# Reordering the middle of an expert block (transposes of h inside both products), and one piece of weight splitting moved from ScalarE to GpSimd

## What was changed

TensorE transposes the first half of h before the last three products of the second half of h, and the second half of h after the first four products of the second layer of weights. ScalarE's list and VectorE's are put in a matching order (`positive` is the Relu, `h_high` the high part of hT; the high part of the next xT comes before the second `h_high`). `logits_2` comes one step later. In layer 2 GpSimd copies the first w2 chunk of the next block (128x768, its high part) after the gather, before the index copy of the scatter, and ScalarE makes only chunk 1 there.

```diff
--- before.py
+++ after.py
@@ -230,6 +230,7 @@
         w1_lo = [sem(f"w1_lo{m}") for m in range(2)]
         w2_hi = [sem(f"w2_hi{m}") for m in range(2)]
         w2_lo = [sem(f"w2_lo{m}") for m in range(2)]
+        w2_first = sem("w2_first")
         h_filled = [sem(f"h_filled{m}") for m in range(2)]
         h_ready = [sem(f"h_ready{m}") for m in range(2)]
         ht_filled = [sem(f"ht_filled{m}") for m in range(2)]
@@ -470,6 +471,16 @@
                                             yrow[:, 0:dst.shape[1]], None, bounds_check=bound,
                                             oob_is_err=False).then_inc(y_stored[m], 16)
 
+                def first_chunk(b):
+
+                    need = pool.value_load(ctl[m][0:1, WAIT, bass.ds(b + 1, 1)], min_val=1, max_val=2 * E + 1)
+                    s = pool.value_load(ctl[m][0:1, SLOT, bass.ds(b + 1, 1)], min_val=0, max_val=NSLOT - 1)
+                    pool.wait_ge(experts_in, need)
+                    pool.wait_ge(y_half[m], b + 1)
+                    nc.gpsimd.tensor_copy(w2c[:, HI, 0:KC, :].rearrange("p k n -> p (k n)"),
+                                          w2s[:, bass.ds(s, 1), 0:KC, :].rearrange("p a k n -> p (a k n)")
+                                          ).then_inc(w2_first, 1)
+
                 pool.wait_ge(x_in[m], 16)
                 pool.wait_ge(xt_filled[m], 1)
                 fetch(tok[:, 1:2], 1)
@@ -483,10 +494,14 @@
                         next_gather(b + 1)
                     scatter(last, final=True)
                 else:
+                    first_chunk(0)
                     scatter(0, first=True)
-                    with pool.Fori(1, count) as b:
+                    with pool.Fori(1, last) as b:
                         next_gather(b)
+                        first_chunk(b)
                         scatter(b)
+                    next_gather(last)
+                    scatter(last)
 
                 pool.wait_ge(y_stored[m], 16 * count)
                 pool.wait_ge(x_in[m], 16 * blocks + 16)
@@ -619,28 +634,36 @@
                 w2_high(s, range(W2C // 2, W2C))
                 act.wait_ge(gates_ready[m], 1)
 
+                def positive(b, f):
+
+                    act.wait_ge(h_filled[m], 2 * b + f + 1)
+                    nc.scalar.activation(h[:, f * FH:(f + 1) * FH], h_ps[f][:], ACT.Relu).then_inc(h_ready[m], 1)
+
+                def h_high(b, f):
+
+                    act.wait_ge(ht_filled[m], 2 * b + f + 1)
+                    nc.scalar.activation(hT[HI][:, 4 * f:4 * f + 4, :].rearrange("p k n -> p (k n)"), ht_ps[f][:],
+                                         ACT.Copy).then_inc(ht_hi[m], 1)
+
                 def block_of(b, tail, more):
                     if more:
                         need, s = expert_of(b + 1)
                     if tail:
                         evac_yt(b)
-                    for f in range(2):
-                        act.wait_ge(h_filled[m], 2 * b + f + 1)
-                        nc.scalar.activation(h[:, f * FH:(f + 1) * FH], h_ps[f][:], ACT.Relu).then_inc(h_ready[m], 1)
-                        if f == 0 and more:
-                            act.wait_ge(experts_in, need)
-                            w1_high(s, 0)
-                    for f in range(2):
-                        act.wait_ge(ht_filled[m], 2 * b + f + 1)
-                        nc.scalar.activation(hT[HI][:, 4 * f:4 * f + 4, :].rearrange("p k n -> p (k n)"), ht_ps[f][:],
-                                             ACT.Copy).then_inc(ht_hi[m], 1)
+                    positive(b, 0)
+                    if more:
+                        act.wait_ge(experts_in, need)
+                        w1_high(s, 0)
+                    h_high(b, 0)
+                    positive(b, 1)
+                    x_high(b + 2)
+                    h_high(b, 1)
                     if more:
                         w1_high(s, 1)
-                    x_high(b + 2)
                     if more:
 
                         act.wait_ge(y_half[m], b + 1)
-                        w2_high(s, range(W2C // 2))
+                        w2_high(s, range(m, W2C // 2))
                     act.wait_ge(y_filled[m], b + 1)
 
                     act.wait_ge(sidx_set[m], b + 1)
@@ -830,6 +853,14 @@
                                                 start=(q == 0), stop=(q == KD - 1))
                     last.then_inc(lg2_filled, 1)
 
+                def h_transposes(b, f):
+
+                    pe.wait_ge(h_ready[m], 2 * b + f + 1)
+                    for q in range(4):
+                        ins = nc.tensor.transpose(ht_ps[f][:, q * P:(q + 1) * P],
+                                                  h[:, (4 * f + q) * P:(4 * f + q + 1) * P], ident[:])
+                    ins.then_inc(ht_filled[m], 1)
+
                 def block_of(b, tail):
 
                     pe.wait_ge(x_hi[m], b + 1)
@@ -844,26 +875,20 @@
 
                             if tail and (f, q) == (0, KD - 1):
                                 results_t(b)
-                            if tail and (f, q) == (1, 0):
+                            if tail and (f, q) == (1, 1):
                                 logits_2(b)
                         if f == 0:
 
                             pe.wait_ge(xt_ready[m], b + 1)
+                        else:
+                            h_transposes(b, 0)
                         for q in range(KD):
                             ins = nc.tensor.matmul(h_ps[f][:], xT[LO][:, q, :], w1c[:, HI, q, cols],
                                                    start=False, stop=(q == KD - 1))
                         ins.then_inc(h_filled[m], 1)
-                    for f in range(2):
-
-                        pe.wait_ge(h_ready[m], 2 * b + f + 1)
-                        for q in range(4):
-                            ins = nc.tensor.transpose(ht_ps[f][:, q * P:(q + 1) * P],
-                                                      h[:, (4 * f + q) * P:(4 * f + q + 1) * P], ident[:])
-                        ins.then_inc(ht_filled[m], 1)
-                        if f == 0:
-
-                            pe.wait_ge(x_in[m], 16 * b + 32)
-                            x_transposes()
+
+                    pe.wait_ge(x_in[m], 16 * b + 32)
+                    x_transposes()
 
                     pe.wait_ge(y_ready[m], b + 1)
                     for f in range(2):
@@ -875,6 +900,8 @@
                             for z in (HI, LO):
                                 nc.tensor.matmul(y_ps[:, 0:DM], hT[HI][:, q, :], w2c[:, z, q, :],
                                                  start=(q == 0 and z == HI), stop=False)
+                            if q == 1:
+                                h_transposes(b, 1)
 
                         pe.wait_ge(ht_ready[m], 2 * b + f + 1)
                         for q in range(4 * f, 4 * f + 4):
@@ -1171,10 +1198,15 @@
                                             w1s[:, bass.ds(s, 1), :, cols].rearrange("p a k n -> p (a k) n"),
                                             w1c[:, HI, :, cols].bitcast(F32), ALU.subtract).then_inc(w1_lo[m], 1)
 
-                def w2_low(s, b):
+                def w2_low(s, b, first=False):
                     for c in range(W2C):
                         ks = slice(KC * c, KC * c + KC)
-                        dve.wait_ge(w2_hi[m], W2C * b + c + 1)
+                        if m == 0:
+                            dve.wait_ge(w2_hi[m], W2C * b + c + 1)
+                        else:
+                            if c == 0 and not first:
+                                dve.wait_ge(w2_first, b)
+                            dve.wait_ge(w2_hi[m], (W2C - 1) * b + c + 1)
                         nc.vector.tensor_tensor(w2c[:, LO, ks, :].rearrange("p k n -> p (k n)"),
                                                 w2s[:, bass.ds(s, 1), ks, :].rearrange("p a k n -> p (a k n)"),
                                                 w2c[:, HI, ks, :].rearrange("p k n -> p (k n)").bitcast(F32),
@@ -1196,7 +1228,7 @@
                 count = dve.value_load(ctl[m][0:1, CUM, E + 1:E + 2], min_val=1, max_val=NBLK)
                 gates_out()
                 x_low(1)
-                w2_low(s, 0)
+                w2_low(s, 0, first=True)
 
                 def logits_row(n):
 
@@ -1215,9 +1247,9 @@
                         nc.vector.tensor_tensor(hT[LO][:, 4 * f:4 * f + 4, :].rearrange("p k n -> p (k n)"), ht_ps[f][:],
                                                 hT[HI][:, 4 * f:4 * f + 4, :].rearrange("p k n -> p (k n)").bitcast(F32),
                                                 ALU.subtract).then_inc(ht_ready[m], 1)
+                    x_low(b + 2)
                     if more:
                         w1_low(s, b + 1, 1)
-                    x_low(b + 2)
 
                     if more:
                         w2_low(s, b + 1)
```

## The computation

```python
# both layers; N, D, E, F = 1536, 384, 8, 1024
e_idx = argmax(logits, axis=1)            # one expert for each token
for e in range(E):
    h = np.maximum(x[mask_e] @ w1[e], 0.0)     # 384 -> 1024
    out[mask_e] = gate_w[mask_e, None] * (h @ w2[e])   # 1024 -> 384
```

## The kernel as it stood

| what | value |
|---|---|
| time, median of 3 runs | 450.99 us (449.27 to 451.81) |
| profiled execution | 450.75 us, span 449.0 us |
| TensorE matmul (PE) | busy 417.4 us, 93% |
| VectorE (DVE) | busy 368.5 us, 82% |
| ScalarE (ACT) | busy 330.4 us, 74% |
| GpSimd (POOL) | busy 119.9 us, 27% |
| the chain that ended last | PE 69%, DVE 17%, issue 4%, DMA 4%, ACT 2%, POOL 1% |
| mean granted TensorE clock | 0.974 of full |

### Profiler output for the unedited kernel

How to read it: one execution, slowest core, us unless ns; L and a number is a source line. 1 busy time by engine, 2 the same in 40 slices (tenths; PEclk the granted TensorE clock), 3 DMA queues, 4 the chain that set the end, 5 groups by cost and what they waited for, 6 DMA issues and landing times.

```text
span 449.0 us, 9221 instructions
## 1 busy us (share of the span) xinstructions
PE 417.4 (93%) x2848; PEld 350.8 (78%) x2848; DVE 368.5 (82%) x547; ACT 330.4 (74%) x556; POOL 119.9 (27%) x151
## 2 busy tenths in 40 slices
PE   8899999778989999999999866999999999999991
PEld 4788888537878888888888733888888888888881
DVE  7999998688868887888888569788888888888860
ACT  1776777257788888888888405799989989998960
POOL 4000000011322222322222201353444544444440
PEclk9999999989999999999999967999999999999997
DMA  8897984537710047681100077768686863010000
GB/s 308 263 394 263 334 274 139 175 107 272 272 36 23 26 167 253 219 290 50 35 31 18 20 220 242 249 230 286 211 288 186 313 212 124 12 44 24 22 18 5
DMA packets 40227, 74.69 MB, mean 166 GB/s; under 512 B 8804, under 2 KB 27582, under 8 KB 40208
## 3 DMA queue, kind: packets, MB, share of 16 engines
q1 hardware_dynamic: 34560, 64.86, 42.6%
q0 software_dynamic: 4096, 9.55, 6.6%
q10 hardware_dynamic: 1552, 0.05, 0.2%
HBM read 69.25 MB, written 8.36 MB: 173 GB/s over the span
## 4 chain that ended last, share of the span: by engine, by line
PE 69%; DVE 17%; issue 4%; DMA 4%; ACT 2%; POOL 1%; ACTq 0%; DVEq 0%; POOLq 0%
PE bank L876 18%; PE bank L842 17%; PE bank L881 8%; PE bank L853 8%; PE bank L860 6%; DMA x_rows<-yrow,sidx 3%; PE bank L668 3%; PE bank L815 2%; DVE A L994 2%; PE bank L829 2%; DVE K L968 1%; DVE pre L963 1%; DVE Q L968 1%; DVE suf L961 1%; DMA xrow<-x_rows,tok 1%
## 5 line engine op out<-in xcount | busy, mean ns | idle before, releaser
L1170 DVE TENSOR_TENSOR w_parts<-w1s,w_parts 128x1536 fp32r<-128x1536 f32 x60 | 105.3, 1758 | 41.0 <-ACT w_parts L593 41.0
L1178 DVE TENSOR_TENSOR w_parts<-w2s,w_parts 128x768 fp32r<-128x768 f32 x120 | 108.0, 957 | 2.5 <-ACT w_parts L600 2.5
L593 ACT ACTIVATE w_parts<-w1s 128x1536 fp32r x60 | 88.6, 1481 | 17.6 <-SPq L350 8.9
L842 PE MATMUL bank<-w_parts,xT_hi 128*128 128x512 f32 x360 | 97.3, 400 | 1.3 <-ACT xT_hi L607 1.3
L876 PE MATMUL bank<-w_parts,hT_hi 128*128 128x384 f32 x480 | 96.2, 341 | 0.4
L600 ACT ACTIVATE w_parts<-w2s 128x768 fp32r x120 | 94.5, 837 | 2.6
L876 PEld LDWEIGHTS bank<-w_parts,hT_hi 128*128 128x128 f32 x480 | 82.5, 188 | 7.2 <-issue 7.2
L842 PEld LDWEIGHTS bank<-w_parts,xT_hi 128*128 128x128 f32 x360 | 67.0, 191 | 13.9 <-DVE w_parts L1170 1.1
L853 PE MATMUL bank<-w_parts,xT_lo 128*128 128x512 f32 x180 | 52.9, 402 | 0.0
L881 PE MATMUL bank<-w_parts,hT_lo 128*128 128x384 f32 x240 | 51.2, 334 | 0.0
L629 ACT ACTIVATE h<-bank 128x512 f32<-128x512 f32 x60 | 35.9, 598 | 18.0 <-PE bank L853 16.9
(11 more groups left out here) (159 smaller groups left out, 509.7 us busy)
## 6 DMA issues: line engine op xcount, KB each, us to landing
w1s<-in_moe_w_dram SPq DMA_DIRECT2D x13, 1536.0 KB, 6.8
w2s<-in_moe_w_dram SPq DMA_DIRECT2D x13, 1536.0 KB, 7.0
rkt<-in_rk_dram SPq DMA_DIRECT2D x8, 768.0 KB, 6.8
w1s<-in_moe_w_dram SPq DMA_DIRECT2D x6, 768.0 KB, 8.9
w2s<-in_moe_w_dram SPq DMA_DIRECT2D x6, 768.0 KB, 7.9
wt<-in_w_dram SPq DMA_DIRECT2D x8, 416.0 KB, 5.1
vt<-in_v_dram SPq DMA_DIRECT2D x8, 288.0 KB, 4.9
x_rows<-out_rows SPq DMA_DIRECT2D x1, 1152.0 KB, 5.7
```

The lines of the kernel that those rows point to most:

```text
L593: nc.scalar.activation(w1c[:, HI, :, cols], w1s[:, bass.ds(s, 1), :, cols].rearrange("p a k n -> p (a k) n"), ACT.Copy).then_inc(w1_hi[m], 1)
L842: nc.tensor.matmul(h_ps[f][:], xT[HI][:, q, :], w1c[:, z, q, cols], start=(q == 0 and z == HI), stop=False)
L1170: nc.vector.tensor_tensor(w1c[:, LO, :, cols], w1s[:, bass.ds(s, 1), :, cols].rearrange("p a k n -> p (a k) n"), w1c[:, HI, :, cols].bitca ...
L1178: nc.vector.tensor_tensor(w2c[:, LO, ks, :].rearrange("p k n -> p (k n)"), w2s[:, bass.ds(s, 1), ks, :].rearrange("p a k n -> p (a k n)"), ...
```

## Forecast, written ahead of the run

TensorE was taken to bound both layers, with a loop through ScalarE, VectorE and GpSimd then bounding layer 2. 451 - 5 (layer 1) + 11 (layer 2) = 457 us, put at 456 for blocks slipping through; range 442 to 467.

## On the chip

The kernel now needs 1.3% more time.

The changed kernel takes 456.56 us (median of 4 runs, 455.23 to 458.52) against 450.97 us (4 runs, 449.27 to 451.81): ratio 1.0132, 95% interval 1.0078 to 1.0186, so it is slower. The profiled executions have spans of 453.5 and 449.0 us.

A forecast was written before the change was run, and what follows sets the result against it.

The forecast's parts named there:

- gain in layer 1: Layer 1: smaller TensorE gaps, including a smaller wait on Relu, give 0.4 us on each of some 13 blocks, 5 us off.
- larger loss in layer 2: Layer 2: a block of 10.7 us against 9.92, a loss of 0.8 us on 14 blocks, 11 us.
- blocks that slip through: Some blocks may escape the loss, so the sum of 457 us was lowered to 456.
- the two engines shut each other out: Layer 2: GpSimd copies and VectorE's weight subtractions exclude each other; a one-column index copy took 1.51 us, ending with the subtraction.
- The loop's length: Layer 2: yrow, ScalarE's work to the second w1 high part, subtraction, copies, yrow again: 10.7 us against 9.92.
- ScalarE's part: Layer 2 loop: 8.95 us busy a block less two w2 chunks of 0.84, 7.3 us, plus 0.5 waiting on TensorE: 7.8.
- The chunk term: Layer 2 loop: GpSimd's new 128x768 copy, about 1.0 us, twice the 0.497 us of a 128x384 copy.
- Handovers: Layer 2 loop: what is left beside ScalarE's work, subtraction and chunk, put at 0.1 us with the index copy.
- the wait of 0.18 us before the logits: Layer 1: a TensorE gap of 0.18 us before the logits, counted among the small gaps the reorder can give back.
- the other gaps: TensorE's remaining small gaps: the weight load's 0.25 us wait before the second products, and the wait on Relu.
- The other side: Layer 2: index copy follows the chunk before VectorE's turn, yrow never waits; about 443 us; chance of faster 0.36.
- ScalarE's relief: Layer 2: ScalarE, without the first w2 chunk, lets the block gain 0.25 us too, if yrow never waits.

The follow-up runs named there:

- the reorder alone: The changed kernel's new order in both layers, but ScalarE makes the first w2 chunk itself instead of GpSimd: 445.16 us, ratio 0.9890 to the kernel before.

## Afterwards

### Why the prediction was right

The forecast was 456 us, from 442 to 467; measured were 456.56 us. It was the sum of a gain in layer 1 and a larger loss in layer 2, and both were there, by the mechanism that was named. That the number fits to 0.6 us is in part luck: gain and loss were both put too large, and the errors cancel. The last 1 us, taken off for blocks that slip through, was not there either: every block of layer 2 but the last took 10.55 us or more.

**The main cause.** In layer 2, ScalarE's scaling of a block's output (`yrow`) waits for GpSimd's copy of an index column. The change puts a 128x768 copy (the chunk: the high part of the first quarter of the next block's w2) right in front of that index copy, at the moment when VectorE wants to start a 1.76 us weight subtraction. The index copy is then shut out until the subtraction ends: 1.71 us for a column of one int32. `yrow` waits 1.79 us for it, and a loop through three engines sets the block at 10.57 us where TensorE had set it at 9.92. Letting `yrow` wait for the stored rows instead, with chunk and index copy as slow as in the change, brought a block to 9.76 us and the kernel to 445.83 us: the wait is worth 10.7 us.

**That the two engines shut each other out** was read from one row of the kernel before: a copy that ended 0.04 us after VectorE's subtraction. The runs confirm it. Cutting the subtraction in two shortened the index copy from 1.71 to 0.91 us. They also show that the two take turns: with the chunk copied twice, VectorE's subtraction went between the copies. The Trainium skill, SBUF — State Buffer, says under "Who interferes with whom" that a VectorE instruction with two SBUF inputs contends with a GpSimd instruction that reads SBUF, and in its summary that the second one to issue is blocked until the first finishes; the 1.71 us agree. The same section exempts a VectorE instruction with at most one SBUF input. The trace agrees here too: with the reorder alone, the index copy took 0.20 us beside an instruction that makes the low part of xT with one input from PSUM.

**The loop's length** was put at 7.8 + 1.8 + 1.0 + 0.1 = 10.7 us and is 10.56 us from one `yrow` (329.13) to the next (339.69). The forecast terms are ScalarE's work up to the second w1 high part, VectorE's subtraction, GpSimd's chunk and the index copy. ScalarE's part is 8.03 us (329.13 to 337.16), with 0.80 us of waiting on TensorE in it where 0.5 was put. Then come 0.15 us to VectorE's start, 2.15 us for the subtraction, 0.04 us to the end of the index copy and 0.19 us to `yrow`. The chunk term was too large: of the copy's 0.83 us only 0.39 us came on top of the subtraction (2.15 instead of 1.76 us), mainly because it had begun 0.3 us before VectorE was ready. Handovers were too small by 0.28 us, ScalarE's part by 0.2. The loss of 0.65 us on 14 blocks is 9.1 us; from first to last scatter of layer 2 it was 8.6 us, where 11 were forecast.

**The gain** was put at 0.4 us on 13 blocks of layer 1, 5 us. It was 0.30 us a block (10.97 to 10.67), and 2.7 us from first to last scatter. Some scatters land late, before and after the change, and lengthen a block; the worst in the changed kernel made one of 12.97 us. In seven other kernels with the same layer 1 the gain was 2 to 6 us. The 1.8 us by which the stretch between the layers was shorter varies as much among kernels that are alike there. The reasons given were partly wrong: I counted the wait of 0.18 us before the logits, but with the logits at their old place, and that wait back, most blocks were still 10.67 us long. Which of the other gaps gives the 0.30 us was not shown.

**The other side**, 443 us if the index copy slipped in ahead of VectorE, was near in its number, but for another reason than the one given: with the reorder alone the kernel took 445.16 us, with blocks of 9.70 us, 0.22 us less than before where 0.25 was put to ScalarE's relief, and ScalarE had no relief there. The condition itself did not arise, because VectorE was already waiting when the chunk copy ended.

**What was not foreseen** is that the half of the change that should help ScalarE has nothing to give. With the chunk left out and made by nobody the block is 9.70 us, exactly as with the chunk on ScalarE. The reorder alone is 1.1% faster than the kernel before (ratio 0.9890, 0.9847 to 0.9933) and the chunk turns that into 1.3% slower.

### What to carry to other kernels

Before a piece of work goes to an engine with idle time, ask who waits for what stands behind it in that engine's list. Here an engine that was 27% busy came to bound a layer, through an index copy of 0.2 us that another engine waited for. A short instruction that shuts out, or is shut out by, another engine costs what is left of the other's instruction; so wait for it only where it is needed, put it into a gap, or cut the long instruction. And when the order of one engine's list is changed, change those of its partners with it: with one of TensorE's two moves put back, the kernel was slower than with none.

### What the runs showed of the hardware

GpSimd's indirect DMAs are held up too. The scatter took 1.03 us where nothing held it up, but in layer 1 of the changed kernel one that is issued 0.40 us into a w1 subtraction takes 2.25 us and ends 0.89 us after it; another, issued 0.02 us after the start of such a subtraction, takes 1.03 us and ends while it runs (timeline):

```profile
205.73 1.81 DVE L1197 TENSOR_TENSOR w_parts<-w1s,w_parts 128x1536 fp32r<-128x1536 f32 x1 [0.85 <-ACT w_parts L608]
205.75 1.03 POOL L470 DMA_INDIRECT x_rows<-yrow,sidx  x1 [4.63 <-DVE yrow L1236]
...
215.99 1.76 DVE L1197 TENSOR_TENSOR w_parts<-w1s,w_parts 128x1536 fp32r<-128x1536 f32 x1 [0.46 <-ACT w_parts L608]
216.39 2.25 POOL L470 DMA_INDIRECT x_rows<-yrow,sidx  x1 [6.77 <-DVE yrow L1236]
```

In layer 2 of the kernel in which `yrow` does not wait for the index, scatters issued among the w2 subtractions take 1.76 us. So the overlap alone does not hold a scatter up: these rows fit a short stretch at its start that has to come before the subtraction or wait for its end, which no experiment tested. Which part of the instruction is held up, the reading of the indices or another, was not tested. With both engines ready they alternated. With the chunk copied twice, GpSimd did not keep its turn by having its next copy ready, and with the subtraction in two pieces VectorE did not keep its own.
